# Gate logits by products and row sums on GpSimd, ScalarE and VectorE instead of TensorE, and an order of its own for the first three tiles

**Trace summary.** One profiled execution on the slowest core, in us unless ns is written; L12 is line 12 of the kernel. 1 busy time (PEld: TensorE's weight loads), 2 busy tenths in 40 slices (PEclk: granted clock), 3 DMA queues, 4 the chain that ended last, 5 costly groups with the idle time before them and its releaser, 6 DMA issues.

```text
span 823.3 us, 16427 instructions
## 1 busy us (share of the span) xinstructions
PE 786.5 (96%) x5334; PEld 748.6 (91%) x5335; DVE 517.6 (63%) x1076; ACT 260.5 (32%) x590; POOL 359.8 (44%) x330
## 2 busy tenths in 40 slices
PE   7869899999999999999999999998999999999994
PEld 7869899999999999999999999998889899999983
DVE  5655665556556556656555555576876777677772
ACT  3134234335335335334433433445000112021330
POOL 4326754433434433533532433246410354348792
PEclk9779899999999999999999999999999999999998
DMA  9875843333422431333423400535421061516640
GB/s 176 168 161 130 194 85 59 58 59 59 86 53 45 91 55 29 80 59 56 87 59 59 87 1 1 171 107 154 127 64 30 19 217 41 176 23 189 191 148 24
DMA packets 154384, 75.68 MB, mean 92 GB/s; under 512 B 108015, under 2 KB 148463, under 8 KB 154320
## 3 DMA queue, kind: packets, MB, share of 16 engines
q1 hardware_dynamic: 142128, 48.86, 29.2%
q10 hardware_dynamic: 9120, 17.30, 7.0%
q0 software_dynamic: 3072, 8.68, 2.8%
HBM read 62.89 MB, written 13.18 MB: 92 GB/s over the span
## 4 chain that ended last, share of the span: by engine, by line
PE 62%; issue 19%; DVE 7%; POOL 6%; POOLq 2%; ACT 1%; DMA 1%; DVEq 0%; SPq 0%; ACTq 0%
PE bank_h L1237 20%; PE bank_o L1404 19%; PE bank_b L1299 5%; POOL expert_w L542 5%; PE bank_c L1291 2%; PE bank_c L1304 2%; PE bank_o L1484 2%; PE bank_a L1310 2%; PE bank_h L1383 1%; PE bank_a L1279 1%; PE bank_h L1459 1%; PE bank_b L1279 1%; PE bank_c L1318 1%; DVE decay L970 1%; PE bank_h L1378 1%
## 5 line engine op out<-in xcount | busy, mean ns | idle before, releaser
L595 POOL TENSOR_TENSOR g_lo<-g,g_hi 128x384 fp32r<-128x384 f32 x111 | 120.5, 1086 | 225.3 <-ACT g_hi L672 225.3
L542 POOL TENSOR_TENSOR expert_w<-raw,expert_w 128x1024 fp32r<-128x1024 f32 (+2 forms) x48 | 105.1, 2216 | 111.5 <-ACT expert_w L643 111.5
L672 ACT CAST g_hi<-g 128x384 fp32r<-128x384 f32 x128 | 66.0, 516 | 232.8 <-DVE g L835 214.6
L1404 PE MATMUL bank_o<-wout_hi,g_hi 128*128 128x320 f32 x384 | 129.9, 338 | 3.2 <-POOL g_lo L595 2.1
L1404 PE MATMUL bank_o<-wout_hi,g_lo 128*128 128x320 f32 x384 | 120.2, 313 | 0.0
L1404 PE MATMUL bank_o<-wout_lo,g_hi 128*128 128x320 f32 x384 | 120.0, 313 | 0.0
L1484 PE MATMUL bank_o<-expert_w,hT_hi 128*128 (+1 forms) x448 | 101.3, 314 | 4.7 <-DVE hT_lo L1169 2.9
L643 ACT CAST expert_w<-raw 128x1024 fp32r<-128x1024 f32 (+2 forms) x48 | 44.0, 980 | 186.5 <-PE bank_h L1463 126.5
L835 DVE TENSOR_TENSOR g<-relu 128x384 f32<-128x384 f32 x128 | 76.6, 599 | 11.3 <-ACT relu L732 10.8
L1404 PEld LDWEIGHTS bank_o<-wout_hi,g_hi 128*128 128x128 f32 x384 | 73.6, 192 | 7.4 <-POOL g_lo L595 2.5
L1484 PEld LDWEIGHTS bank_o<-expert_w,hT_hi 128*128 128x128 f32 x448 | 74.0, 188 | 5.7 <-issue 5.7
(11 more groups left out here) (268 smaller groups left out, 1634.7 us busy)
## 6 DMA issues: line engine op xcount, KB each, us to landing
forget_bc<-forget_rows SPq DMA_DIRECT2D x48, 256.0 KB, 4.6
raw<-in_moe_w_dram ACTq DMA_DIRECT2D x12, 512.0 KB, 3.7
raw<-in_moe_w_dram ACTq DMA_DIRECT2D x12, 480.0 KB, 6.4
ex_x<-regions SPq DMA_DIRECT2D x28, 192.0 KB, 2.3
q_in<-in_q_dram SPq DMA_DIRECT2D x24, 160.0 KB, 3.3
k_in<-in_k_dram SPq DMA_DIRECT2D x24, 160.0 KB, 4.0
v_in<-in_v_dram SPq DMA_DIRECT2D x24, 160.0 KB, 4.3
o_in<-in_o_gate_dram SPq DMA_DIRECT2D x24, 160.0 KB, 4.2
```

The source lines that it names most:

```text
L542: pool.tensor_tensor(lo, raw[0:rows, slot, 0:cols], hi[0:rows].bitcast(F32), ALU.subtract).then_inc(lo_split, 1)
L595: pool.tensor_tensor(g_lo[:, r, :], g[:, s, :], g_hi[:, r, :].bitcast(F32), ALU.subtract).then_inc(glo_ready, 1)
L672: act.copy(g_hi[:, r, :], g[:, s, :]).then_inc(ghi_ready, 1)
L1404: ins = pe.matmul(bank_o[j][:, 0:DM], part[:, r, t], w[:, f, :], start=(f == 0 and n == 0), stop=(f == NF - 1 and n == 2))
```

**Timings so far.**

- median of 3 runs: 819.94 us (818.16 to 826.71)
- profiled execution, its own time: 825.45 us, span 823.3 us
- PE busy: 786.5 us (96%)
- PE weight load busy: 748.6 us (91%)
- DVE busy: 517.6 us (63%)
- ACT busy: 260.5 us (32%)
- POOL busy: 359.8 us (44%)

**Reference program.**

```python
# 4 batches, 8 heads, 768 positions, head_dim 40; all float32
def _attn_ref(q, k, v, i_gate, f_gate, o_gate):     # gated linear attention, chunked by the kernel
    for t in range(S):
        m_new = np.maximum(f_gate[:, :, t] + m, i_gate[:, :, t])
        f_stab, i_stab = np.exp(f_gate[:, :, t] + m - m_new), np.exp(i_gate[:, :, t] - m_new)
        C = f_stab * C + i_stab * outer(v_t, k_t);  n = f_stab * n + i_stab * k_t
        y[:, :, t] = sigmoid(o_gate_t) * (C @ q_t) / max(abs(n . q_t), 1)
x  = y as (3072 tokens, 320)
x2 = relu(x @ w_in) ** 2 @ w_out                    # w_in 320 x 2048, w_out 2048 x 320
logits = x2 @ w_gate                                # w_gate 320 x 8
expert = argmax(logits); gate = softmax(logits)[expert]
out = gate * (relu(x2 @ w1[expert]) @ w2[expert])   # 8 experts, 320 x 1024 and 1024 x 320
```

**Patch.** The gate logits of the first six blocks no longer touch TensorE. The gate's weights are loaded once, broadcast to all partitions, and turned by ScalarE to one row of 320 per expert (`turn_gate`). A logit is then the row sum of x2 times such a row: for experts 0 to 3 GpSimd multiplies (`make_term`, one 128x320 product per step, 12 per block) and ScalarE sums (`sum_term`); for experts 4 to 7 VectorE does both in one instruction (`sum_terms`, 12 per block). The nine transposes, nine matmul products and twelve copies per block go. Apart from that, the first three tiles leave `half` and get a written-out order on each engine (`first_tiles`): tile 1 no longer waits for the stride, tile 2's decay scan comes before tile 1's output in VectorE's order, and the state update of tile 2 moves behind its output. The dummy matmuls that TensorE runs between phases (`keep_busy`) go from 30 to 20 in this stretch, at other places.

```diff
@@ -62,13 +62,16 @@
     AWAY = 1 << 22
     STEPS = 5
     RING = 2
-    TURN_AT = 3
-    LOGITS_AT = TURN_AT + 9
-    CHOOSE_AT = LOGITS_AT + 3
+    TERMS_AT = 3
+    VTERMS_AT = {3: 2, 5: 2, 7: 1, 8: 2, 10: 2, 12: 1, 13: 2}
+    POOL_E = 4
+    PTERMS, VTERMS = TB * POOL_E, TB * (E - POOL_E)
+    CHOOSE_AT = TERMS_AT + 12
     LAG = 2
     RANKS_AT, SCATTER_AT, STORED_AT, SPLIT_AT = 1, 4, 9, 5
     PADDED = 2
...
@@ -127,6 +131,10 @@
     forget_bc, end = at(
         raw_at, ("forget_bc", (P, 2, HB * P), F32), ("forget_bc2", (P, 2, HB * P), F32))
     assert end <= raw_at + 4 * RING_AT * PC
+    (gate_cols, gate_top), end = at(raw_at + 4 * RING_AT * PC, ("gate_cols", (P, E, DM), F32), ("gate_top", (P, KA, E), F32))
+    assert end <= top[0]
...
@@ -153,6 +161,8 @@
     x2T_at = top[0]
     (x2T,) = region(("x2T", (P, TB, 3, P), F32))
     x2T_end = top[0]
+    (gate_low,), end = at(x2T_at, ("gate_low", (P, DM - KA, E), F32))
+    assert end <= x2T_end
...
@@ -433,7 +437,13 @@
             for e in range(E):
                 for n in range(PADDED):
                     sp.dma_start(regions[e * REGION + n * P:e * REGION + (n + 1) * P, :], pad[:, :]).then_inc(regions_padded, 16)
-            for n in range(NC, 2 * NC - 1):
+            load_tile(1, 0)
+            load_tile(1, 1)
+            sp.wait_ge(lo_split, NFP)
+            gates = w_gate.rearrange("k e -> (k e)")
+            sp.dma_start(gate_top[:, :, :].rearrange("p k e -> p (k e)"), gates[0:KA * E].partition_broadcast(P)).then_inc(gate_cols_in, 16)
+            sp.dma_start(gate_low[:, :, :].rearrange("p k e -> p (k e)"), gates[KA * E:DM * E].partition_broadcast(P)).then_inc(gate_cols_in, 16)
+            for n in range(NC + 2, 2 * NC - 1):
                 load_tile(n // NC, n % NC)
             for b in range(B - 2):
...
@@ -444,6 +454,8 @@
             sp.wait_ge(decays, 2 * TILES)
             sp.wait_ge(ordered, 1)
+            sp.wait_ge(pterm_summed, PTERMS * (BLOCKS - 2))
+            sp.wait_ge(vterm_summed, VTERMS * (BLOCKS - 2))
             expert = expert_labelled(sp, 0)
...
+            def first_tiles():
+                weigh_v(0, 0)
+                weigh_k(0, 0)
+                weigh_v(0, 1)
+                weigh_k(0, 1)
+                for n in range(2):
+                    split_lo(ffn_slot(n), *ffn_piece(n), n + 1)
+                weigh_v(0, 2)
+                weigh_k(0, 2)
+                for n in range(2, FIRST_PIECES):
+                    split_lo(ffn_slot(n), *ffn_piece(n), n + 1)
             def half(tiles, m):
...
@@ -577,6 +609,8 @@
                             scatter(1 - block_par(tiles))
                         if step == STORED_AT and later:
                             pool.sem_inc(rows_free, 1)
+                        if later and tiles is not None and TERMS_AT <= step < TERMS_AT + PTERMS:
+                            make_term(m, step - TERMS_AT, block_par(tiles))
                         if tiles is None and step == 10:
                             pool.wait_ge(dest_ready, BLOCKS)
                             scatter(0)
@@ -586,6 +620,15 @@
                         n = (step - SPLIT_AT) // 2
                         split_lo(n, *expert_piece(0, n), NFP + n + 1)
+            def make_term(m, k, par):
+                if m == 1 and k == 0:
+                    pool.wait_ge(gate_turned, 2)
+                n = (m - 1) * PTERMS + k
+                pool.wait_ge(x2_copied, (m - 1) * TB + k // POOL_E + 1)
+                need(pool, pterm_summed, n - 1)
+                pool.tensor_tensor(terms[:, n % 2, :], x2[:, par, k // POOL_E, 0:DM], gate_cols[:, k % POOL_E, :], ALU.mult).then_inc(pterm_ready, 1)
             def glo(m, f):
...
@@ -692,16 +736,19 @@
                 act.wait_ge(shift_ready, m + 1)
                 act.activation(shifted[:, :, :], shifted[:, :, :], ACT.Exp).then_inc(exp_ready, 1)
-            def take_turned(m, step):
-                k = step - TURN_AT
-                act.wait_ge(h_ready, m * NF + step + 1)
-                if step < LOGITS_AT:
-                    act.copy(x2T[:, k // 3, k % 3, :], bank_h[step % 2][:, BT:BT + P]).then_inc(turn_copied, 1)
-                else:
-                    j = step - LOGITS_AT
-                    act.wait_ge(hot_ready, m)
-                    act.copy(logit_sums[:, j, :], bank_h[step % 2][:, BT:BT + E]).then_inc(logits_copied, 1)
+            def turn_gate():
+                act.wait_ge(gate_cols_in, 32)
+                act.copy(gate_cols[:, :, 0:KA], gate_top[:, :, :].rearrange("p k e -> p e k")).then_inc(gate_turned, 1)
+                act.copy(gate_cols[:, :, KA:DM], gate_low[:, :, :].rearrange("p k e -> p e k")).then_inc(gate_turned, 1)
+            def sum_term(m, k):
+                n = (m - 1) * PTERMS + k
+                act.wait_ge(hot_ready, m)
+                act.wait_ge(pterm_ready, n + 1)
+                act.activation(terms[:, n % 2, :], terms[:, n % 2, :], ACT.Copy,
+                               accum_out=logit_sums[:, k // POOL_E, k % POOL_E:k % POOL_E + 1]).then_inc(pterm_summed, 1)
...
+            def first_tiles():
+                open_gate(0, 0)
+                start_tile(0, 1)
+                split_first(0)
+                split_first(1)
+                open_gate(0, 1)
+                split_xhi(0, 0)
+                start_tile(0, 2)
+                split_first(2)
+                open_gate(0, 2)
+                split_xhi(0, 1)
+                split_first(3)
+                split_xhi(0, 2)
             def half(tiles, m):
...
@@ -723,8 +796,8 @@
                         split_xhi(tiles[0], tiles[1] + TB - 1)
                     if m is not None:
                         ghi(m, step - 1)
-                        if prev and tiles is not None and TURN_AT <= step < CHOOSE_AT:
-                            take_turned(m, step)
+                        if prev and tiles is not None and TERMS_AT < step <= TERMS_AT + PTERMS:
+                            sum_term(m, step - TERMS_AT - 1)
                         if prev and step == RANKS_AT:
                             take_ranks(m)
...
@@ -890,6 +963,19 @@
                     dve.wait_ge(rows_free, k)
                 dve.tensor_scalar(dest_i[:, :], dest_f[:, :], float(AWAY), None, ALU.add).then_inc(dest_ready, 1)
+            def sum_terms(m, step, par):
+                if m == 1 and step == TERMS_AT:
+                    dve.wait_ge(gate_turned, 2)
+                done = sum(n for at_step, n in VTERMS_AT.items() if at_step < step)
+                for k in range(done, done + VTERMS_AT.get(step, 0)):
+                    j, e = k // (E - POOL_E), POOL_E + k % (E - POOL_E)
+                    dve.wait_ge(x2_copied, (m - 1) * TB + j + 1)
+                    n = (m - 1) * VTERMS + k
+                    need(dve, vterm_summed, n - 1)
+                    dve.scalar_tensor_tensor(summed[:, n % 2, :], x2[:, par, j, 0:DM], 1.0, gate_cols[:, e, :], ALU.mult, ALU.mult,
+                                             accum_out=logit_sums[:, j, e:e + 1]).then_inc(vterm_summed, 1)
             def take_logits(n, src):
...
@@ -965,6 +1051,8 @@
                     need(dve, kw_ready, n)
+                    if n == 1:
+                        dve.wait_ge(probs_ready, n * 2)
...
@@ -998,7 +1086,7 @@
                     dve.wait_ge(den_steps, n * 3 + 3)
                     dve.tensor_tensor(y[:, :, 0:D], y[:, :, 0:D], den[:, :].unsqueeze(2).to_broadcast([P, H, D]), ALU.mult).then_inc(y_scaled, 1)
-                    if c < NC - 1:
+                    if c < NC - 1 and n != 2:
                         update_state(b, c)
                     dve.wait_ge(y_scaled, n + 1)
...
@@ -1008,6 +1096,8 @@
                     dve.wait_ge(x_written, n + 1)
                     dve.tensor_copy(x_tile[:, DM:3 * P], x_tile[:, 2 * P:DM]).then_inc(x_ready, 1)
+                    if n == 2:
+                        update_state(b, c)
                 if d == STEPS:
...
@@ -1040,17 +1130,24 @@
                 for rows, mine, new in spans:
                     dve.tensor_tensor(mine, mine, new, ALU.add).then_inc(state_updated, 1)
+            def first_tiles():
+                for c, d in ((0, 1), (0, 2), (1, 1), (0, 3), (1, 2), (0, 4), (2, 1), (0, STEPS), (1, 3), (1, 4),
+                             (2, 2), (1, STEPS), (2, 3), (2, 4), (2, STEPS)):
+                    mix(0, c, d)
             def half(tiles, m):
                 prev = m is not None and not (m == 0)
                 for step in range(NF):
-                    for j, d in chunk_tile(step, m) if tiles else ():
+                    for j, d in chunk_tile(step) if tiles else ():
                         mix(tiles[0], tiles[1] + j, d)
                     if tiles is None and step == 1:
                         order_experts()
                     if prev and step == RANKS_AT + 1:
                         destine(m)
                     if prev and tiles is not None and step == CHOOSE_AT:
```

(102 more changed lines are left out.)

31 lines of the change are left out of this document (8 added, 23 removed).

**After the run.** Run time went up by 1.3%.

The changed kernel takes 833.59 us (median of 4 runs, 830.45 to 836.82) against 822.23 us for the kernel before in the same comparison: a ratio of 1.0127, 95% interval 1.0079 to 1.0175. It is 10 to 11 us slower, where 803 us was forecast. The profiled execution took 832.42 us.

The account below looks back on a forecast made before the run. TensorE was taken to bound the six blocks (busy 74.92 of 75 us in a middle block). 819.9 us - 16.2 removed + 3 of new waits - 3.5 at the start = about 803 us, range 797 to 812.

Parts of the forecast that it names:

- The removed work: Six blocks: 54 transposes of 0.11 us and 18 logit groups of 0.57 us leave TensorE, saving 5.9 + 10.3 = 16.2 us.
- 3 us back in all: Six blocks: added work in the queues of GpSimd, VectorE and ScalarE makes some steps wait, estimated to cost 3 us.
- The durations alone: Per block: 12 GpSimd products 11 us, 12 VectorE fused sums 6 us, 12 ScalarE sums about 0.5 us each; weight turning 2.5 us once.
- The start: First three tiles: the new order takes 4.4 us off the chain, part held back by DMA and weight splitting; 3.5 us gained.
- the scan that was to leave the chain: Start: tile 2's scan of 2.30 us, in front of tile 1's output, was to come off the chain.
- The way to the other side: Six blocks: row sums delay ReLU to low part, TensorE waits 0.5 us in 72 steps, 36 us; 836 us; slower had 0.04.
- The lag of two steps: Six blocks: TensorE's lag of two steps was said to speak against the waits that lead to 836 us.

**Why the prediction was wrong.**

The forecast was 803 us: 819.9 us less 16.2 us of TensorE work removed and 3.5 us gained at the start, plus 3 us of new waits. Measured: 833.59 us against 822.23, a ratio of 1.0127.

**The removed work was sized right.** Six blocks lost 54 transposes of 0.11 us and 18 groups of logit matmuls of 0.57 us. With GpSimd's products and ScalarE's sums left out, TensorE was busy 367.8 us in the six blocks, against 384.0 us in the kernel that has only the new start and the gate logits on TensorE. Both ran there at a granted clock of 1.00, and the difference is 16.2 us.

**The step that failed is "3 us back in all".** The six blocks went from 387.5 to 400.3 us with 16.2 us of work gone, so 29 us came back. 13.6 us of it is TensorE idle time (14.1 against 0.5 us). Another 13.7 us is the clock: added up over stretches of 2 us it cost 17.1 us there, against 3.4 us before. The remaining 2 us are not explained. The 3 us had no row behind it: the prediction said that some steps would wait in the engines' queues, but did not look at which.

**The main cause** is that the new row sums made VectorE's scaled scores, and at block ends its output tile, later than TensorE needed them, and that behind most of the long waits TensorE ran at the lower clock. Of its 14.1 us of idle time in the six blocks 8.6 us were waits for the scaled scores and 2.6 us for the output tile. The prediction looked at how full the engines are (45 of 75 us for VectorE) and took the rest for slack. The slack that counted was 2.3 us: 0.8 us that VectorE waited for TensorE's scores ahead of scaling them, and 1.5 us that the scaled scores then lay ready before TensorE used them, in the block that was looked at.

Two delays met there. ScalarE waited 1.25 us for a GpSimd product, which stood behind the issue of three scatter transfers, and summed it ahead of its ReLU and its copies, so that VectorE's next square started 2.3 us later against TensorE's work. Then two fused sums (0.82 us) stood right before VectorE's two decay scans, and the scans grew by 0.53 us under GpSimd's products (in all six blocks from 1597 to 1804 ns each). TensorE then waited 1.29 us, and ran at 0.76, 0.50 and 0.89 of full speed in the next three stretches of 4 us, which cost 3.4 us more. Each of the six blocks has one such wait, of 1.28 to 1.44 us, at the tile where both delays meet; where only VectorE's sums stood in the way TensorE waited 0 to 0.5 us. Five of the six waits were followed by a clock loss of 3.4 us.

**The same work in another order gave most of the loss back.** With VectorE's same 12 sums per block moved behind the scaled scores, and in front of its waits for TensorE, the blocks took 380.6 us and the kernel 817.02 us against 824.17 (0.9931, 0.9896 to 0.9965), though VectorE was busy longer in these blocks (298 against 282 us).

**It took more than one added load.** The blocks took 377.5 us without VectorE's sums, 369.5 us without GpSimd's products and ScalarE's sums, 384.3 us without ScalarE's sums alone, 376.9 us with GpSimd's products cut to 8 columns, and 400.3 us with all. The single gains (22.8, 30.8, 16.0, 23.4 us) add up to far more than the 29 us: as long as the loads together fit in the local slack they are nearly free, and the one that goes past it pays in idle time and clock. Each of these blocks was traced once, and two traces of the same work in them differed by 3 us.

**The durations alone were near.** Undisturbed, a fused product and sum took 484 ns (500 was forecast), and a ScalarE sum 469 ns (0.5 us); the reads of the accumulator, 80 and 188 ns, mostly overlap what follows. A GpSimd product took 1041 ns, not 900, and turning the weights took ScalarE 5.4 us once, not 2.5. What was not thought of at all is the lengthening of neighbours. GpSimd's work can slow VectorE's where VectorE reads two operands from SBUF: the scan was 1804 ns with the full products and 1604 ns with narrow ones, the sums 585 and 484 ns, while the scaled scores, which read one operand from PSUM, kept 691 ns against 692 before. The Trainium skill (GPSIMD Engine Reference, Key points) says the same, that GpSimd shares its SBUF interfaces with VectorE and contends with instructions that have two SBUF inputs; by that rule, the trace agrees.

**The start** was to give 3.5 us. With the new order alone the kernel took 0.9979 of the time before (0.9944 to 1.0013), some 2 us less, which isn't told from nothing. The changed kernel's trace reaches the first copy of the ranks 5.7 us earlier than the one before, but kernels with this same start reach it at 121.6 to 130.4 us, with 12 to 20.5 us lost to the clock ahead of it. Of the scan that was to leave the chain, 2.34 us were still on it, behind a transfer of its input that took until 31.1 us.

**The way to the other side** was named, with 836 us: the sums delay ReLU, square, high and low part, and TensorE waits 0.5 us in each of 72 steps. The time was close by luck. The delay does begin at the ReLU, but of the waits of TensorE's weight loads 11.3 us were for the scaled scores, 9.8 of them in six places, and only 2.9 us for the low part, and half of the loss was the clock, which that way left out. The lag of two steps mostly protects the second product, as the prediction said; the scaled scores have no such lag. The chance of 0.04 for a slower kernel was too small.

**What stays open:** over all six blocks, how much of GpSimd's share acts by slowing VectorE, and how much by ScalarE, whose sums waited 13.2 us for GpSimd ahead of a ReLU, 10.3 us of it at the six places. At the tile looked at it was 0.5 us of longer scans against 2.3 us by way of ScalarE. The narrow products changed both. A kernel with ScalarE's sums, or GpSimd's product behind the scatter, in later steps wasn't tried. Why the sixth wait was followed by no lower clock, and why the clock fell twice in the kernel before with no wait ahead, isn't known either.

**What to carry to other kernels.**

Where the bounding engine is full and the helpers are half idle, read the helpers' slack at the place of the insertion: how long does the helper wait for the bounding engine just before the result that this one needs next? Put new work right in front of such a wait, not between an input and that result; the same sums in other steps were worth 16 us here (1.0127 against 0.9931 of 822 us). Add up the delays of every helper on the way to that result, and look for the step where one of them is already held up: here ScalarE behind GpSimd's scatter gave 2.3 us, VectorE's sums and scans 1.35 us, against a slack of 2.3 us. And price a wait of TensorE by more than its length: here a wait of 1.3 us was followed in five of six cases by 3.4 us lost to the clock.

**What the runs showed of the hardware.**

- TensorE's granted clock fell to 0.50 (1.2 GHz) after a stretch in which it was busy 2.88 of 4 us, and was 0.89 in the third stretch after it. With VectorE's sums in other steps, where TensorE idled 7.5 and not 14.1 us in the six blocks, they ran at 0.99 and not 0.96. All four executions of the changed kernel had a mean clock of 0.956 to 0.961, and 19 of the kernel before had 0.969 to 0.984. The Trainium skill (TensorE: Matmul & The Clock Gate, Part 1: The HAM clock gate) puts it as a gate that is throttled by default and that TensorE's own activity opens. The trace agrees in part: five of six waits of 1.28 to 1.44 us were followed by a lower clock, but in the kernel before it also fell twice, to 0.57 from 308 to 312 us and to 0.64 from 437 to 441 us, with TensorE busy all through the 8 us ahead.
- A scaling of 128x320 with both operands in SBUF took 485 ns before and up to 1.3 us once it ran at the same time as GpSimd's subtraction, also in the kernel without GpSimd's new products (mean 1306 ns).
- A sum on ScalarE has a read of its accumulator of 188 ns beside the 469 ns for 128x320; on VectorE the read is 80 ns. Both overlap: the next instruction started 0.47 us after the start of a sum on ScalarE, and 0.41 us after it on VectorE.
- A scan of 128x512 took 1804 ns on average in the changed kernel, but 1592 ns with VectorE's sums in other steps and 1593 ns without them, under GpSimd products of the same width. So the lengthening depends on how the two engines' instructions fall in time.
